# The last down tile of a run placed in the next run's first set, and the last output block added and stored by column tile

## The edit

For every run but the last, down tile 41 leaves the end of its run and stands in the next run's first set, between the sixth and the seventh term, as the down tiles of the other sets do. The load of the weights that take its slot, and VectorE's `out_21`, which reads its sums, move behind it; `out_21` now follows `set_rest`. In the last run, tile 41 signals after its first column tile too, and the last addition and the last store are done in two halves, one for each column tile.

```diff
--- before.py
+++ after.py
@@ -512,6 +512,7 @@
             sem("value2_ready"), sem("value1_ready"), sem("gate2_ready"), sem("silu1_ready"), sem("silu2_ready"))
         u1_ready, u2_ready, u_sum = sem("u1_ready"), sem("u2_ready"), sem("u_sum")
         tile_high, tile_split, tile_done = sem("tile_high"), sem("tile_split"), sem("tile_done")
+        last_half_done = sem("last_half_done")
         tile_landed = [sem(f"tile_landed{i}") for i in range(WRING)]
         lead_copied, fifth_copied, two_of_out, three_of_out = (
             sem("lead_copied"), sem("fifth_copied"), sem("two_of_out"), sem("three_of_out"))
@@ -743,16 +744,23 @@
                         store(r - 1, (11, 22, 21, 12)[j - 1])
                     if j:
                         load_tile(NTILES * r + j - 1 + WRING)
+                    elif r:
+                        load_tile(NTILES * r - 1 + WRING)
                     if n + 2 < SETS:
                         load_weights(n + 2, (0, 3))
                     if 5 <= j < 5 + KD and r + 1 < RUNS:
                         load_y(r + 1, [j - 5])
-                for i in range(BESIDE - 1, NTILES):
+                for i in range(BESIDE - 1, NTILES - 1):
                     load_tile(NTILES * r + i + WRING)
-            for x in (11, 12, 22, 21):
+            for x in (11, 12, 22):
                 store(RUNS - 1, x)
-            for x in (11, 12, 22, 21):
+            at = START_OF[-1]
+            for m in range(2):
+                sp.wait_ge(out_ready[21], RUNS + m)
+                sp.dma_start(out[2 + m, :, at:at + HALF[-1]], three[:, m, 0:HALF[-1]]).then_inc(out_stored[21], 16)
+            for x in (11, 12, 22):
                 sp.wait_ge(out_stored[x], 16 * RUNS)
+            sp.wait_ge(out_stored[21], 16 * RUNS + 16)
 
         @block.gpsimd
         def _(pool):
@@ -1096,6 +1104,8 @@
                     mm = product(part_banks[name][m][:, 0:h], hl(lambda a: w[:, a, m * P:(m + 1) * P]),
                                  hl(lambda a: x[:, a, 0:h]), k == 0 and name not in ("B21", "B22"), k == PAIRS - 1,
                                  skip_group_check=True)
+                    if (r, i, m) == (RUNS - 1, NTILES - 1, 0):
+                        mm.then_inc(last_half_done, 1)
                 mm.then_inc(tile_done, 1)
 
             for e in PLAN:
@@ -1139,8 +1149,11 @@
                         term(n, i)
                     if j:
                         down_tile(r, j - 1)
+                    elif r:
+                        down_tile(r - 1, NTILES - 1)
                     term(n, 6)
-                for i in range(NT2 - 1, NTILES):
+
+                for i in range(NT2 - 1, NTILES if r + 1 == RUNS else NTILES - 1):
                     down_tile(r, i)
 
         @block.scalar
@@ -1796,6 +1809,17 @@
                 once.wait_ge(three_of_out, 2 * r + 2)
                 nc.vector.tensor_tensor(fifth[:, :, 0:h], three[:, :, 0:h], fifth[:, :, 0:h], ALU.add
                                         ).then_inc(out_ready[22], 1)
+
+            def out_last():
+                h = HALF[-1]
+                once.wait_ge(out_ready[22], RUNS)
+                for m in range(2):
+                    if m == 0:
+                        once.wait_ge(last_half_done, 1)
+                    else:
+                        once.wait_ge(tile_done, NTILES * RUNS)
+                    nc.vector.tensor_tensor(three[:, m, 0:h], acc[:, m, 0:h], three[:, m, 0:h], ALU.add
+                                            ).then_inc(out_ready[21], 1)
 
             def out_21(r):
                 h = HALF[r]
@@ -1892,13 +1916,14 @@
                         sum_of_u(r, "T3", j // 2 - 1)
                     elif r:
                         out_22(r - 1)
-                        out_21(r - 1)
                     if j == NT2 - 2:
                         tile_lo(r, BESIDE)
                     elif j == NT2 - 1:
                         tile_lo(r, BESIDE - 1)
                         tile_lo(r, BESIDE + 2)
                     set_rest(n)
+                    if j == 0 and r:
+                        out_21(r - 1)
                 sum_of_u(r, "T2", PAIRS - 1)
                 sum_of_u(r, "T3", PAIRS - 1)
                 for e in AFTER_SETS:
@@ -1915,7 +1940,7 @@
                     elif e == ("out", 12) and r + 1 == RUNS:
                         out_12(r)
                         out_22(r)
-            out_21(RUNS - 1)
+            out_last()
 
 
 # ---- launch ------------------------------------------------------------------------------
```

## The program it belongs to

```python
def _moe_ref(x, w_in, w_out, alpha):          # 512 -> 2048 -> 512
    h = x @ w_in
    g = np.maximum(h, 0.0) + alpha * np.minimum(h, 0.0)
    return (g @ w_out).astype(np.float32)

def _moe2_ref(x, w_gate, w_val, w_out):       # 512 -> 1536 -> 512
    g = x @ w_gate
    silu = g * (1.0 / (1.0 + np.exp(-g)))
    val = x @ w_val
    return (silu * val @ w_out).astype(np.float32)
```

## Baseline

| | before |
|---|---|
| median of 3 runs | 1580.92 us (1580.76 to 1581.72) |
| profiled execution, its own time | 1582.86 us |
| profiled execution, span | 1581.0 us |
| PE busy | 1558.2 us (99%) |
| DVE busy | 1117.6 us (71%) |
| ACT busy | 708.6 us (45%) |
| granted TensorE clock | 0.999 |
| DMA, mean over the span | 185 GB/s |

### Its profile

One profiled execution on the slowest core, in us unless ns is written; L12 is line 12 of the kernel. 1 busy time (PEld: TensorE's weight loads), 2 busy tenths in 40 slices (PEclk: granted clock), 3 DMA queues, 4 the chain that ended last, 5 costly groups with the idle time before them and its releaser, 6 DMA issues.

```text
span 1581.0 us, 24842 instructions
## 1 busy us (share of the span) xinstructions
PE 1558.2 (99%) x9330; PEld 1437.1 (91%) x9330; DVE 1117.6 (71%) x1967; ACT 708.6 (45%) x1412; POOL 176.6 (11%) x193
## 2 busy tenths in 40 slices
PE   8999999999999999999999999999999999999998
PEld 5999999999999999999988888888888889999998
DVE  4555678877898778887855586557765685677665
ACT  4565557555775557645621253223421251234123
POOL 2654331000100000014300000000000000000000
PEclk9999999999999999999999999999999999999999
DMA  7443233332543335357576766776666667887857
GB/s 271 116 129 115 78 88 99 119 119 99 174 137 134 119 112 172 91 192 264 200 243 198 239 205 183 245 233 216 185 231 218 222 201 258 304 264 244 280 199 220
DMA packets 132502, 293.15 MB, mean 185 GB/s; under 512 B 13456, under 2 KB 41120, under 8 KB 132384
## 3 DMA queue, kind: packets, MB, share of 16 engines
q1 hardware_dynamic: 120544, 249.08, 49.8%
q0 software_dynamic: 11840, 42.48, 7.0%
HBM read 239.61 MB, written 51.90 MB: 184 GB/s over the span
## 4 chain that ended last, share of the span: by engine, by line
PE 84%; DVE 11%; ACT 2%; DMA 1%; issue 1%; SPq 0%; POOL 0%; ACTq 0%; DVEq 0%; POOLq 0%
PE acc L1018 10%; PE side L805 9%; PE h L805 9%; PE side L806 9%; PE side L807 9%; PE h L807 9%; PE h L806 9%; PE acc L1022 5%; PE acc L805 5%; PE acc L807 5%; PE acc L806 5%; DVE piece L1453 2%; DVE mixed L1453 2%; DVE floats L1671 1%; DVE g L1453 1%
## 5 line engine op out<-in xcount | busy, mean ns | idle before, releaser
L1018 PE MATMUL acc<-g,w 128*128 128x288 f32 x1792 | 273.4, 295 | 0.0
L1018 PEld LDWEIGHTS acc<-g,w 128*128 128x128 f32 x1792 | 249.9, 189 | 0.0
L805 PE MATMUL h<-attn,mixed 128*128 128x288 f32 x512 | 158.1, 309 | 6.7 <-DVE g L1453 3.6
L1151 ACT ACTIVATE g<-floats 128x288 fp32r<-128x288 f32 x192 | 85.3, 445 | 171.3 <-DVE floats L1671 119.7
L1339 ACT ACTIVATE rows_b<-side 128x512 f32<-128x512 f32 (+1 forms) x60 | 33.4, 557 | 285.6 <-PE side L807 285.6
L1022 PE MATMUL acc<-g,w 128*128 128x288 f32 x896 | 156.8, 297 | 0.0
L807 PE MATMUL h<-attn,mixed 128*128 128x288 f32 x512 | 151.5, 296 | 0.0
L806 PE MATMUL h<-attn,mixed 128*128 128x288 f32 x512 | 151.3, 295 | 0.0
L1022 PEld LDWEIGHTS acc<-g,w 128*128 128x128 f32 x896 | 131.7, 189 | 0.3 <-DVE g L1453 0.3
L1151 ACT ACTIVATE piece<-floats 128x512 fp32r<-128x512 f32 (+3 forms) x217 | 128.6, 617 | 4.8 <-PE side L807 2.9
L1453 DVE TENSOR_TENSOR g<-floats,g 128x288 fp32r<-128x288 f32 x192 | 87.5, 456 | 50.4 <-ACT g L1151 49.1
(11 more groups left out here) (291 smaller groups left out, 3961.6 us busy)
## 6 DMA issues: line engine op xcount, KB each, us to landing
ring<-w_scratch SPq DMA_DIRECT2D x90, 512.0 KB, 4.5
wring<-d_scratch SPq DMA_DIRECT2D x168, 256.0 KB, 2.9
ring_c<-w_scratch SPq DMA_DIRECT2D x60, 512.0 KB, 4.1
w_scratch<-piece POOLq DMA_DIRECT2D x36, 512.0 KB, 3.7
floats<-w_in SPq DMA_DIRECT2D x64, 256.0 KB, 3.2
ring_b<-w_scratch SPq DMA_DIRECT2D x30, 512.0 KB, 4.8
d_scratch<-piece POOLq DMA_DIRECT2D x42, 256.0 KB, 3.8
ring<-d_scratch SPq DMA_DIRECT2D x42, 256.0 KB, 2.9
```

Of the source, the lines that this page charges most:

```text
L805: pe.matmul(dst, w[0], x[0], start=start, stop=False, **kw)
L1018: pe.matmul(acc[:, m, 0:CH], w2[:, j, x, m * P:(m + 1) * P], g[:, s % 2, 0, :], start=False, stop=False)
L1151: return nc.scalar.activation(dst, src, ACT.Copy, **kw)
```

## Expected

TensorE bounds the second layer, busy 99% of the span, so only waits can go: 2.2 us at four boundaries plus 1.1 us at the end, 3.3 us, giving 1577.6 us (0.21% less), range 1576.8 to 1578.7 us.

## Timing with the edit

Run time stayed within half a per cent, down by 0.21%.

| | before | after |
|---|---|---|
| median, 18 executions each, taken side by side | 1582.23 us (1580.20 to 1583.83) | 1579.32 us (1577.04 to 1581.89) |
| ratio, 95% interval | | 0.9979 (0.9973 to 0.9985) |
| profiled execution, its own time | 1582.86 us | 1578.34 us |
| span | 1581.0 us | 1576.5 us |

The kernel is 0.21% faster, between 0.15% and 0.27%. The median of before was 1580.92 us in the first three executions and 1582.23 us in these 18, which include those three, so the base of before stands 1.3 us higher here than where it was first shown.

A forecast was written before the change was run, and what follows sets the result against it.

The forecast's parts named there:

- a tile in front of the seventh term: First set of a run: with a tile of 1.0 to 1.4 us there, VectorE's sum is long done before TensorE needs it.
- The size of a boundary: TensorE's loss at a run's first set: 0.56 us by matmul group distances, against 0.24 us average listed wait.
- The end: After the last matmuls: halved addition 0.46 us and halved store perhaps 0.6 us off the path, together 1.1 us.
- The addition's term: Last VectorE add: 0.96 us becomes two of about 0.50, the first under the last matmuls; 0.46 us saved.
- The store's term: Last store: half of the bytes takes perhaps 0.6 us off, estimated from a 2.0 us wait for the store.
- VectorE's tighter order: out_21 stands before the second set's start; about 0.2 us of room in the first 384-column run before holding up a term.
- the base and the width of the range: Whole kernel: 3.3 us less gives 1577.6 us, range 1576.8 to 1578.7; upper side from returned loss and little store saving.
- the boundaries' term: Four run boundaries, first set of each later run: 4 x 0.56 = 2.2 us of TensorE's lost time removed.

## Review

### Why the prediction was right in its mechanism and wrong in its time

**The main cause.** The change took 2.25 to 2.36 us of TensorE's lost time from the four run boundaries and 0.9 us from the end. In the first set of a run TensorE had only one term to do (1.36 us at 512 columns) while VectorE did two operations in a row (0.69 us each and the steps between them), and the last tile of the run before now fills that gap. In the kernel before, at the second run's first set:

```profile
973.69 0.69 DVE L1720 TENSOR_TENSOR rows_b<-side,rows_a 128x512 f32<-128x512 f32 x1 [0.86 <-PE side L807]
...
974.51 0.69 DVE L1726 TENSOR_TENSOR u_a<-h,rows_b 128x512 f32<-128x512 f32 x1
...
974.62 0.39 PE L807 MATMUL side<-blocks_b,ring_c 128*128 128x512 f32 x1
...
975.26 0.50 PE L805 MATMUL h<-blocks_b,ring_b 128*128 128x512 f32 x1 [0.25 <-DVE u_a L1726]
...
975.60 0.40 PE L806 MATMUL h<-blocks_b,ring_b 128*128 128x512 f32 x1
...
975.84 0.40 PE L807 MATMUL h<-blocks_b,ring_b 128*128 128x512 f32 x1
```

Measured on the same 72 matmuls, the boundaries went from 16.91, 16.91, 13.75 and 13.09 us to 16.32, 16.32, 13.18 and 12.48 us in the traces of the kernel before and after (the fourth came to 12.59 us when the kernel after was repeated). With the moved tile alone the boundaries gave 2.25 us in the trace, with the end alone the end gave 0.87 us. The timed runs say 0.9979 (0.9973 to 0.9985), 3.3 us, and 0.9981 (0.9972 to 0.9990), 3.0 us, when repeated.

**The gap was the tile's absence and not VectorE's load.** The prediction said that a tile in front of the seventh term would let the sum be done in time. Moving only the addition of the previous run's block out of VectorE's way left four waits, 1.1 us, in the one execution traced; it took no more than 0.04 us off any of the first three boundaries, and the fourth took 0.10 us more. With the tile moved, the seventh term came 1.0 us after the sum was ready.

**The size of a boundary.** The prediction read 0.56 us from the distance of the matmul groups instead of the 0.24 us of idle time in the list of waits, and multiplied by four: 2.2 us. It was 0.57 to 0.61 us and 2.36 in all. The reading was right: taking the listed idle alone would have given 1.0 us. The lines above show what the list leaves out. At the pace of 0.23 us the term's first matmul would have started at 974.85, and it started at 975.26, 0.41 us late. Only 0.25 us of this are listed, because the matmul before it is shown for 0.39 us, 0.16 us beyond the pace. Behind the wait the next starts are 0.34 and 0.24 us apart and not 0.23, and over the six matmuls of the term this costs another 0.15 us (1.51 us and not 1.36): 0.56 in all.

**The end.** Forecast 0.46 us of addition and 0.6 us of store, 1.1 together; measured 0.37 and 0.49, 0.86 together. The addition's term was too large because it put a half at 0.50 us, half of what a pair of such halves had taken. Each half takes 0.55 us; in a pair the second starts 0.47 us behind the first and overlaps it. What stays behind TensorE is one whole half: the matmuls ended at 1573.46, the second half started at 1573.52 and ended at 1574.07, 0.61 us behind them, where the whole addition had ended 1.00 us behind. The store's term took a share of a 2.0 us wait as if time went with bytes; half of the bytes took 2.47 us where all of them took 2.94 to 2.97. By these two sizes 192 KB cost 0.47 to 0.50 us, and a store of nothing would take about 2.0 us, an estimate. The Trainium skill, "DMA: Bandwidth & Descriptors", section "Anatomy of one DMA — SWDGE (gpsimd) path", states such a fixed part of about 2.0 us for a DMA, most of it the wait until the target memory confirms the last byte (it was fitted for DMAs issued by GpSimd; this store is SyncE's). The estimate from these stores agrees with it.

**VectorE's tighter order.** The prediction found 0.2 us of room in the first run of 384 columns and named a hold-up there as a risk. It didn't come: the 59 us behind that boundary took 58.93 us before and 58.94 us after.

**The step that failed: the base and the width of the range.** The prediction subtracted 3.3 us from 1580.92 us, the median of three executions, and set 1576.8 to 1578.7 us about it for what the change itself might do. The measured median is 1579.32 us. Of 18 executions of the kernel before only two were under those three executions' median; their median was 1582.23 us, and in three later comparisons 1582.35, 1583.25 and 1582.24 us. From 1582.23 the same sum gives 1578.9 us, with 1579.32 measured. So the step that failed is the level from which the sum was taken, by 1.3 us, and the range, which had no term for it. A fourth execution of the kernel before was known, the profiled one with 1582.86 us, and lay 1.9 us above that median. That the forecast of 3.3 us comes so near to the 3.2 us of the traces is in part luck: the boundaries' term was 0.16 us too small and the end's 0.24 us too large.

**What spreads the executions.** One kernel's executions differ by 3.6 to 6 us, as much as the change gives. Part of it is waits for down-tile weights in the two runs of 384 columns, which differ from trace to trace but come at the same places: behind loads sent near 1411, 1436 and 1565 us, where TensorE waits 4 to 5.5 us later. The chain of waits shows the load in the trace before and in the trace after:

```profile
1411.44 5.27 DMA wring<-d_scratch
...
1565.57 4.95 DMA ring<-d_scratch
```

```profile
1409.32 5.47 DMA wring<-d_scratch
```

A down tile lasts 1.03 us at 384 columns, and a load is sent when the fifth tile ahead of its own is done, so it has 4 x 1.03 = 4.1 us to land; these took 4.95 to 5.5 us, where the median on the page is 2.9 to 3.0, and what is over 4.1 us is the listed wait (5.27 - 4.1 = 1.2 us, 4.95 - 4.1 = 0.9, 5.47 - 4.1 = 1.4). The one near 1411 us was sent 1.9 us behind two loads of weights for the next run's sets and 6.4 us behind two more (three of 512 KB and one of 256 KB). Those near 1436 and 1565 us had only other down-tile loads about them; what made them late was not found. The DMA share and the rate in 1400 to 1432 us of the kernel after, against 1240 to 1290 us, in a run of 512 columns without such a wait (columns: span of time, its length, busy us of PE, PEld, DVE, ACT and POOL with counts, PE clock, DMA share, GB/s):

```profile
1240.00:1290.00 50.00, 50.00 (x223) 41.38 (x222) 39.08 (x47) 21.78 (x27) 0.00 (x0) 1.00 0.63 206
1400.00:1432.00 32.00, 30.62 (x176) 30.07 (x175) 26.96 (x37) 18.11 (x26) 0.00 (x0) 1.00 0.79 261
```

With half of the bytes of the down tiles in these two runs the kernel after had none of these waits in the list, its median was 1.5 us lower in the same comparison, and its 8 executions lay within 2.3 us instead of the 5.5 us of the full kernel's 11 (3.1 us in six executions of a second comparison). The rest of the spread comes from other places: in the kernel before with half loads it was still 3.5 us. In the traces at full clock the second layer's stretch begins between 792.4 and 793.9 us, apart from one at 795.2 us, and four of the eleven traces, that of the kernel before among them, have a stretch of 3.4 us at a granted clock of 0.5 between 500 and 512 us; in the kernel before, which had it from 502.88 us, the 30 matmuls from 498.51 us on took 0.8 us longer than the same ones in the kernel after, and TensorE had just waited 1.57 us for VectorE. The one traced execution with a mean clock of 0.94 came to that point 10 us late. What decides in which execution these come was not tried.

**What stays open.** With all loads as they are, the moved tile alone gave 0.9994 (0.9985 to 1.0003) and the end alone 0.9996 (0.9987 to 1.0005). With the loads halved the moved tile gave 2.4 us, as its trace says, but then the end gave 2.2 us in the medians where the trace has 0.9. So it is not excluded that with full loads the moved tile gives part of its gain back in longer waits for weights. The traces don't decide it: outside the boundaries the two runs of 384 columns took 238.8 to 240.2 us in three traces with the tile at its run's end and 239.2 to 240.3 us in four with it moved. Each part's size rests on the traces; the timed runs size the whole change well, and each part only within a microsecond or more.

### What to carry to other kernels

Read the cost of a short wait of TensorE from the distance of the matmul starts on both sides of it, not from the listed idle time: here 0.57 to 0.61 us against 0.25 to 0.30 in the list. Look for the one place of a repeating schedule where the filler is missing; a tile that must be done anyway filled it here, and what reads its sums had room later. And where a change is worth 0.2%, ask first how far apart single executions of the kernel before lie: here the base from three of them was off by 1.3 us, for a change of 3.

### What was not expected of the hardware

A store of 192 KB behind another of the same size took 2.47 us from the addition's end to the end of the span, one of 384 KB 2.94 to 2.97 us. Loads of 256 KB that take 2.9 to 3.0 us in the median took up to 5.5 us at a DMA share of 0.79 over the stretch. In the one traced execution whose clock was recorded at 0.95 from 820 to 1580 us, the stretches of 684 matmuls took the same 155.04 us as in the traces at 1.00.
